# A recurrent attention feeding two expert layers, on one core: the order of ScalarE's work, of VectorE's half-tile operations, and two products a step on TensorE

### What is the reference?

```
mag = sqrt(a_re**2 + a_im**2);  scale = minimum(mag, 0.999) / (mag + 1e-6)
ar, ai = a_re * scale, a_im * scale
for t in range(768):
    new_re = ar[t] * S_re - ai[t] * S_im
    new_im = ar[t] * S_im + ai[t] * S_re
    S_re, S_im = new_re + outer(k[t], v[t]), new_im
    y[t] = q[t] @ S_re
```

### Which lines change?

ScalarE's order within a step is rewritten. `logs` moves from the end of the even step of stage 1 into the odd step of stage 2, behind the copies of QT, KT and xT, and `seed_turn` and `decays` follow it there; `onward_out` moves from the end of the odd step to the even step behind it, after the copies of QT and KT; `y_rows` moves ahead of `steps_out` in even steps; in odd steps xT is copied before `decays`. No ScalarE operation is added or dropped, up to table loads.

On VectorE `square_sum`, `log_ratio` and `log_decay` move out of the state's chain of `kept` and `added` to behind the last `added` and `across`.

On TensorE `gate_rows` moves ahead of `near`, `factors` behind `values`, and `onward` behind `key_values`, to the end of the odd step. The product of `flip` in `phases` is taken in fp32r, from a copy of the triangular matrix that VectorE makes once. A new function `warm` issues one product of 128 rows, 32 stationary and 256 moving columns in fp32 into partitions 96 to 127 of bank TQ, which nobody reads; it stands at the start of a step with transposes and ahead of `key_values`. Built, the program has 96 of them.

```diff
-        turn, flip = sb("turn", [P, BH, D]), sb("flip", [P, BH, D])
+        turn, flip = sb("turn", [P, BH, D]), sb("flip", [P, BH, D], F32R)
+        tri_r = sb("tri_r", [P, P], F32R)
...
@@ ScalarE, step
-                if stage == 2:
-                    seed_turn(*hf[:2])
                 if n < NG:
                     turned_q(i, g)
                     turned_k(i, g)
                 if g % 2 == 1:
-                    if batch:
-                        decays(*batch)
                     if n >= 5 and (n - 5) // 2 < NT:
...
                         nc.scalar.activation(xT[:, ((g - 1) // 2) % 2], PH[:, 0:DM], ACT.Copy).then_inc(s["xt_out"], 1)
+                    if stage == 2:
+                        logs(*hf[:2])
+                    if stage == 0:
+                        if batch:
+                            decays(*batch)
+                        squares(*hf[:2])
+                        absolute(*hf[:2])
+                    if n >= 3 and n - 3 < NG:
+                        y_rows(i, g)
+                    if stage == 2:
+                        seed_turn(*hf[:2])
+                    if batch and stage != 0:
+                        decays(*batch)
                 else:
                     if batch:
+                        onward_out(*batch)
                         rounded(*batch)
+                    if n >= 3 and n - 3 < NG:
+                        y_rows(i, g)
+                    if batch:
                         steps_out(*batch)
                     if stage == 1:
                         magnitude(*hf[:2])
...
-                if stage == 1:
-                    logs(*hf[:2])
-                if g % 2 == 1 and batch:
-                    onward_out(*batch)
@@ VectorE, step
-                if stage == 1:
-                    square_sum(*hf[:2])
-                if stage == 3:
-                    log_ratio(*hf[:2])
...
-                if stage == 3:
-                    log_decay(*hf[:2])
...
                 if prep:
                     across(i, g)
+                if stage == 3:
+                    log_ratio(*hf[:2])
+                    log_decay(*hf[:2])
                 if stage == 1:
+                    square_sum(*hf[:2])
                     denominator(*hf[:2])
                     cap(*hf[:2])
@@ TensorE
-                nc.tensor.matmul(out, mats[:, C_TRI, :], flat(flip, b), start=False, stop=False)
+                nc.tensor.matmul(out, tri_r[:], flat(flip, b), start=False, stop=False)
...
+            def warm():
+                nc.tensor.matmul(TQ[C2:P, 0:2 * P], mats[:, C_ID, C2:P], mats[:, C_TRI:C_TRI + 2, :], start=True, stop=True)
...
                 if prep:
+                    warm()
                     turned(i, g, "q")
                     turned(i, g, "k")
-                if batch:
-                    (near if odd else factors)(*batch)
-                if live:
-                    score(i, g)
                 rows = odd and n >= 5 and (n - 5) // 2 < NT
                 if rows:
                     gate_rows(i, g)
+                if batch and odd:
+                    near(*batch)
+                if live:
+                    score(i, g)
                 if n >= 3 and n - 3 < NG:
                     values(i, g)
                 if batch and odd:
                     if rows:
                         wait(pe, s["xt_out"], rows_before(i, g, 1))
                     phases(*batch)
-                    onward(*batch)
+                if batch and not odd:
+                    factors(*batch)
                 if not odd and n >= 6 and (n - 6) // 2 < NT:
                     logits(i, g)
                 if live:
+                    warm()
                     key_values(i, g)
+                if batch and odd:
+                    onward(*batch)
```

More of the change, by code:

```diff
@@ L149, in attention @@
                  "q_turned k_turned q_ev k_ev q2b_ok scored masked kv_ok m_ok t_ok s_ok y_ok y_out "
-                 "xt_ok xt_out lg_ok lg_out y_st0 y_st1").split()
+                 "xt_ok xt_out lg_ok lg_out y_st0 y_st1 tri_ok").split()
         s = {n: sem(n) for n in names}
@@ L444, in step @@
                         magnitude(*hf[:2])
[L445 to L451, removed]
-                if stage == 3:
[L453 to L456, removed]
-                if stage == 1:
-                    logs(*hf[:2])
-                if g % 2 == 1 and batch:
-                    onward_out(*batch)
+                    if batch:
+                        cos_sin(*batch)
+                    if stage == 3:
+                        angle(*hf[:2])
+                    if n >= 6 and (n - 6) // 2 < NT:
+                        wait(act, s["lg_ok"], rows_before(i, g - 1, 1))
+                        nc.scalar.activation(lg[:, bass.ds(i * B + (g - 6) // 2, 1), :], PH[:, 0:2 * E], ACT.Copy).then_inc(s["lg_out"], 1)
             act.wait_ge(s["zeroed"], 8)
@@ L479, in _ @@
             decays(0, 1)
-            onward_out(0, 1)
             def tile(i, more, static):
@@ L544, in signed @@
                 wait(dve, s["flip_ok"], t * 2 + (hf + 1))
-                nc.vector.scalar_tensor_tensor(out=part(turn, hf), in0=part(flip, hf), scalar=1.0, in1=part(ratio, hf),
+                nc.vector.scalar_tensor_tensor(out=part(turn, hf), in0=part(flip, hf).bitcast(F32), scalar=1.0, in1=part(ratio, hf),
                                                op0=ALU.add, op1=ALU.mult).then_inc(s["turn_ok"], 1)
@@ L690, in _ @@
             dve.wait_ge(s["zeroed"], 8)
+            nc.vector.tensor_copy(tri_r[:], mats[:, C_TRI, :]).then_inc(s["tri_ok"], 1)
             square_sum(0, 0)
@@ L845, in step @@
                 if live:
+                    warm()
                     key_values(i, g)
+                if batch and odd:
+                    onward(*batch)
             pe.wait_ge(s["cst_in"], 48)
             pe.wait_ge(s["zeroed"], 8)
+            pe.wait_ge(s["tri_ok"], 1)
             near(0, 0)
```

### Where does the old version spend its time?

The page is one execution under the profiler, slowest core; times in us unless marked ns, Lnnn a source line. Parts: engine busy times, 40 slices in busy tenths (PEclk is TensorE's granted clock), DMA queues, the critical chain, the costliest instruction groups (busy, mean ns, idle before and its releaser), DMA issues. The chain is left out here.

```text
span 1193.0 us, 27871 instructions
## 1 busy us (share of the span) xinstructions
PE 1024.5 (86%) x10432; PEld 869.5 (73%) x10433; DVE 653.0 (55%) x1369; ACT 567.5 (48%) x911; POOL 212.9 (18%) x193
## 2 busy tenths in 40 slices
PE   0777976887787698864999999999989999999997
PEld 0454744655565465653999999999968888888886
DVE  4497866866785886865555555555562122121220
ACT  7587755755865775520444444544452222222221
POOL 2222211211211212222110000000002222212222
PEclk9788787876875877975999999999989999999999
DMA  9223431421431431129133133302000000000000
GB/s 187 59 48 61 92 64 36 95 61 36 95 68 42 81 67 22 29 86 343 29 127 126 30 117 127 111 1 106 0 1 1 27 19 9 27 1 27 14 14 27
DMA packets 172059, 74.98 MB, mean 63 GB/s; under 512 B 152864, under 2 KB 165280, under 8 KB 171936
## 3 DMA queue, kind: packets, MB, share of 16 engines
q1 hardware_dynamic: 165408, 59.15, 19.7%
q0 software_dynamic: 3072, 9.44, 2.4%
q10 hardware_dynamic: 3456, 4.72, 1.1%
HBM read 63.86 MB, written 9.44 MB: 61 GB/s over the span
## 5 line engine op out<-in xcount | busy, mean ns | idle before, releaser
L1164 PE MATMUL B<-xT,W 128*128 x1488 | 173.9, 277 | 1.3 <-ACT xT L970 1.3
L1164 PEld LDWEIGHTS B<-xT,W 128*128 128x128 f32 x1488 | 171.6, 194 | 2.0 <-issue 2.0
L1093 DVE TENSOR_TENSOR W2l<-W,W2h 128x768 fp32r<-128x768 f32 x124 | 113.2, 955 | 37.9 <-ACT W2h L990 37.4
L1349 PE MATMUL L<-zT,high 128*128 128x512 f32 x324 | 127.4, 393 | 1.8 <-DVE zT_low L1308 1.8
L1349 PE MATMUL L<-zT_low,high 128*128 128x512 f32 x324 | 127.2, 393 | 0.0
L1349 PE MATMUL L<-zT,low 128*128 128x512 f32 x324 | 127.1, 392 | 0.0
L990 ACT ACTIVATE W2h<-W 128x768 fp32r x124 | 104.4, 846 | 34.4 <-PE B L1182 31.6
L298 POOL TENSOR_TENSOR qn<-qe,trig 128x384 f32<-128x384 f32 x48 | 57.0, 1187 | 316.4 <-ACT trig L370 256.5
L1251 POOL TENSOR_TENSOR h_low<-h_full,hz 128x512 fp32r<-128x512 f32 x36 | 46.4, 1290 | 317.0 <-ACT hz L1286 317.0
L1321 DVE TENSOR_TENSOR m<-L,m 128x512 f32<-128x512 f32 x36 | 24.9, 691 | 132.2 <-PE L L1349 132.2
L1286 ACT ACTIVATE hz<-h_full 128x512 fp32r<-128x512 f32 x36 | 22.8, 632 | 151.4 <-DVE h_full L1327 151.4
(11 more groups left out here) (171 smaller groups left out, 2073.9 us busy)
## 6 DMA issues: line engine op xcount, KB each, us to landing
W<-in_moe_w SPq DMA_DIRECT2D x16, 1536.0 KB, 10.1
are<-in_a_re SPq DMA_DIRECT2D x12, 384.0 KB, 3.9
aim<-in_a_im SPq DMA_DIRECT2D x12, 384.0 KB, 5.2
qin<-in_q SPq DMA_DIRECT2D x24, 192.0 KB, 3.2
kin<-in_k SPq DMA_DIRECT2D x24, 192.0 KB, 3.5
vin<-in_v SPq DMA_DIRECT2D x24, 192.0 KB, 2.9
vblk<-in_v SPq DMA_DIRECT2D x96, 48.0 KB, 2.4
attention_rows<-ysb ACTq DMA_DIRECT2D x24, 192.0 KB, 2.8
```

What stands on the lines that cost most here:

```text
L1093: nc.vector.tensor_tensor(W2l[:, g], w2raw[:, bass.ds(base + g * GC, GC)], W2h[:, g], ALU.subtract).then_inc(s["w2_low_ok"], 1)
L1164: ins = nc.tensor.matmul(banks[2 * p + half][:, j % 4 * P:(j % 4 + 1) * P], W1[:, w, c * FF + j * P:c * FF + (j + 1) * P], xf[:, bass.ds(x ...
L1349: ins = nc.tensor.matmul(out_, stationary(a_, c), moving(b_, c), start=(c == 0 and k == 0), stop=(c == count - 1 and k == 2))
```

### How fast was the old version?

| | us |
|---|---|
| median of 3 runs | 1203.65 (1199.33 to 1205.38) |
| profiled execution | 1194.79 |
| its span | 1193.0 |
| ScalarE busy in the span | 567.5 |
| VectorE busy in the span | 653.0 |
| TensorE busy in the span | 1024.5 |

### What did the forecast say?

It took a chain of waits through all engines, none full, as the bound. Five ordinary half-tiles and five loop ends save 11.5 + 17 = 28.5, less 3 for last-tile fill-ins: 25, so 1203.65 - 25 = 1178 us, range 1150 to 1212 (own 1163 to 1192).

### Faster or slower?

New time over old: 0.9861, so faster.

The changed kernel takes 1185.05 us, median of 4 runs (1184.14 to 1185.76); the kernel before took 1201.49 (1198.68 to 1205.38) in the same comparison. The ratio is 0.9861, 95% interval 0.9827 to 0.9894: 16 us faster. The forecast was 1178, its own range 1163 to 1192.

A forecast was written before the change was run, and what follows sets the result against it.

The forecast's parts named there:

- half-tiles: Stretches from one stage 1 state operation to the next, four steps later; ordinary ones forecast at 38.0 us, saving 2.3.
- loop ends: Half-tiles containing the end of the hardware loop's body: forecast 43.1 us against 46.5, saving 3.4, five of ten.
- last leg: Stretch from stage 0's state to stage 1's state, forecast at 5.3 us on VectorE.
- the one for the root: New VectorE wait in the stage 1 step, before the denominator, until ScalarE's root is ready: 2.2 us.
- The seed wait: Second new VectorE wait, after stage 2's state: exact_den ready at 11.55 waits for ScalarE's seed until 14.0, 2.45 us.
- the wait of 2.1 before the signed angle: VectorE's wait for the arctangent after stage 3's state, claimed to go, filled by the two moved log operations, 1.74 us.
- xT's stall: TensorE's phases waiting for ScalarE's copy of xT, 53.2 us in 16 places before; claimed to go.
- the ring: Chain fac, root, denominator, logs, seed through the engines; 5.8 us of TensorE's stage 1 work lies on it.
- the doubling: Risk that a second tiling-mode change doubles both fill-ins on the ring: 1.1 us a half-tile, 11 us less gain.
- Rival 1: The clock stays high in the attention, half-tiles of 37.0 and 39.6 us: 1156 us, chance 0.18.
- Rival 2: Waits only change place, each half-tile saving 0.8 us: 5 us in all, 1199 us, chance 0.14.
- Rival 3: Slower, as TensorE's work on the ring doubles at the low clock: 1231 us at 80% low, chance 0.16.

The follow-up runs named there:

- e1_no_fill: The changed kernel without its 96 fill-in products: 1177.26 us, ratio 0.9798 against the kernel before.

### Why was the prediction right, and where it was not?

- **The half-tiles.** Forecast 38.0 and 43.1 us; of the nine behind the first, six ordinary ones measured 37.8 to 40.1 and three loop ends 43.5 to 43.7. Part of that was luck. The legs of the ordinary half-tile from 397.83 are 8.9, 11.7, 10.4 and 7.5, against 10.95, 10.8, 9.85 and 5.3 at the high clock: the forecast's first leg was 2 us too long, its last 2.2 too short. Against before, the six ordinary ones won 1.9 us each (forecast 2.3) and the loop ends 2.4 (forecast 3.4).
- **The missed term** is the last leg. Summed over the ten half-tiles, before and after, the leg from stage 2 to 3 went from 165.8 to 126.8 us and that from 3 to 0 from 107.9 to 105.0; the one from stage 0 to 1 went from 62.6 to 81.6, and that from 1 to 2 from 78.6 to 89.9. The step "VectorE, stage 0's state to stage 1's: 6.2 less the square sum = 5.3" took VectorE for the bound. `whole` comes later there: `onward`, a fill-in and `tail` were all moved ahead of it, each costed where it stood and none for what is queued behind it. Because VectorE was late by this wait, the one for the root that I had put at 2.2 measured 1.0; when `whole` was moved first it measured 2.44 on the mean (24.4 in 10 places): near its price, and paid in place of the other. So the 38.3 us for `whole` are not 38 us to be won: taken away alone, they gave 3.5. The seed wait, forecast at 2.45, measured 3.07.
- **The logs** were a step with the wrong sign. "So the wait of 2.1 before the signed angle goes, filled by work that stood in the chain" took the wait from the trace of before. With xT's stall gone the arctangent comes earlier, and 0.8 of the wait were left for 1.9 us of work. The leg from stage 2 to 3 did get shorter, as forecast, and the other three gave back more than that: 5 us lost without fill-ins, 8 with them.
- **The count.** I took five loop ends among ten half-tiles. There are three: the wait `PE TQ <- issue` stands in 3 places after the change, and it did before too. By the forecast's own prices that is 2.2 us too much. Nine half-tiles won 380.7 - 362.4 = 18.3 us, three of them 7.1. The tenth is the first one: 34.2 became 40.9, and its start moved from 68.0 to 70.7. Before, VectorE waited only 2.1 us in it, and `phases` 0.5 for xT, so hardly anything could be won; after, VectorE waits 8.9 us in it, and 2.6 for `whole` just ahead of it. With 1.0 won in the run-out this is 18.3 - 6.7 - 2.7 + 1.0 = 9.9 us by the traces, where 25 were forecast (by the medians 16, since the profiled execution of before was a quick one). The sum had given the first half-tile a gain like the others; the 9.4 us that it and its start lost instead are the largest miss.
- **The fill-ins.** Two on the ring at 0.55 a half-tile and 3 us in the last tile made 14 us; measured 8. By the traces of e1_no_fill and the change these are 6.3 in the ten half-tiles, 1.1 ahead of them and 0.5 behind, so the last tile's 3 us were too much. Their start-to-start at the high clock is 0.55 (364.04 to 364.59) and 0.99 at the low one (392.17 to 393.16), near the 0.55 and 1.05 of the forecast, with no sign of a further drain. That speaks against the doubling worked out from the Trainium skill, TensorEngine Tiling (Array Packing), Key Properties: if the mode goes by the shapes (128 rows by 32 columns, between products of 96 and 128 columns), it changes on both sides of these products, and the extra 11 us are not there.
- **Rival 1, the clock stays high**, came half true over 50 to 500 us: 0.85 for 0.78, short of the 0.9 that was to show it. The rise belongs to the fill-ins; the new orders without them left it at 0.78 (e1_no_fill), though xT's stall was gone. The Trainium skill, TensorE: Matmul & The Clock Gate, HAM oscillation, is borne out in that gaps filled with products went with a higher granted clock. It isn't borne out as a reason to fill them here: the three kernels with fill-ins are slower than their twins without.
- **Rival 2, the waits only change place**, was in good part what happened: of the 41.9 us won in two legs 30.3 came back in the other two. What was left is more than the 5 us of that rival.
- **Rival 3** did not come; the stretches stood at 0.80 and 0.87. Right were also: xT's stall gone, fp32r 0, VectorE's write of it unchanged, TensorE waiting for `fade`. Two slips in the sums change nothing: 31.6 plus 5.3 is 36.9, and rival 3 breaks even at 51% low, not 54, once the 3 us of the last tile are in it.

### What carries over to other kernels?

When a chain through several engines sets the time, price an instruction that is moved or added by everything queued behind it on its own engine, and follow that queue to the next engine; ScalarE's new order cost 32 us alone and, with TensorE's, saved 35 (TensorE's alone was not tried). An operation taken out of a chain and put at its end is not free because the engine waits there: compare when the next engine's input then comes. Count repeats (loop ends, the first tile) from the waits, and build a change in its parts: here two parts of five gave twice the gain of all of them.

### What did the runs show of the hardware?

Products that nobody reads raised the granted clock in the attention from 0.77 or 0.78 to 0.84 to 0.86, and cost 8 to 21 us in three pairs of kernels. The product of `flip` before and after, by line (duration in ns, min/median/max):

```profile
L730 PE MATMUL PH<-flip,mats x48: 486/486/847, 34.8 to 491.0; 128*128 128x384 f32 x48
```

```profile
L733 PE MATMUL PH<-flip,tri_r x24: 628/632/1095, 34.3 to 481.2; 128*128 128x384 f32 x24
```

In fp32r one instruction of 632 ns does what two of 486 did; the next product starts 0.56 us behind it (385.85 to 386.41), where it was 0.74 behind the pair (308.55 to 309.29). VectorE's write of `flip` takes 550 ns in either type.
